# Two products instead of four for the row of maxima, a narrower last key tile, and another order of loads and sends

**Profile.** The page is one execution under the profiler, slowest core; times in us unless marked ns, Lnnn a source line. Parts: engine busy times, 40 slices in busy tenths (PEclk is TensorE's granted clock), DMA queues, the critical chain, the costliest instruction groups (busy, mean ns, idle before and its releaser), DMA issues.

```text
span 1138.2 us, 18246 instructions
## 1 busy us (share of the span) xinstructions
PE 1115.3 (98%) x6632; PEld 1025.8 (90%) x6633; DVE 500.1 (44%) x1038; ACT 408.9 (36%) x762; POOL 252.7 (22%) x326
## 2 busy tenths in 40 slices
PE   5999999999999999999999999999999999999998
PEld 5999999999889898989998999899999999999997
DVE  6556565768334343434343433544333333333222
ACT  5555555534223332323332333333223222222222
POOL 8566567721110101010101012510010100100000
PEclk9999999999999999999999999999999999999999
DMA  8888777534534343534343735511101110100000
GB/s 191 208 230 191 186 167 165 125 119 147 175 131 167 113 174 104 174 111 166 120 166 120 164 123 150 204 55 38 48 19 47 38 47 18 37 28 0 28 1 28
DMA packets 88703, 128.62 MB, mean 113 GB/s; under 512 B 33532, under 2 KB 43004, under 8 KB 88640
## 3 DMA queue, kind: packets, MB, share of 16 engines
q1 hardware_dynamic: 76128, 96.06, 29.5%
q0 software_dynamic: 7280, 21.77, 6.5%
q10 hardware_dynamic: 5232, 9.96, 3.0%
HBM read 87.52 MB, written 31.06 MB: 104 GB/s over the span
## 4 chain that ended last, share of the span: by engine, by line
PE 96%; DVE 3%; ACT 1%; issue 1%; DVEq 0%; ACTq 0%
PE bank L1551 25%; PE bank L1553 24%; PE bank L1552 24%; PE bank L1669 9%; PE bank L1585 3%; PE bank L1651 2%; PE bank L1650 2%; PE bank L1715 2%; PE bank L1598 2%; PE bank L1630 1%; PE bank L1847 1%; DVE negmax L1129 1%; PE bank L1618 0%; DVE k_aux L1089 0%; ACT xth L933 0%
## 5 line engine op out<-in xcount | busy, mean ns | idle before, releaser
L1522 DVE SCALAR_TENSOR_TENSOR gg<-tt,bank 128x384 f32<-128x384 f32 x96 | 53.2, 554 | 198.6 <-ACT tt L1059 198.6
L1059 ACT ACTIVATE tt<-bank 128x384 f32<-128x384 f32 x96 | 47.2, 492 | 229.1 <-PE bank L1553 227.5
L1669 PE MATMUL bank<-v_aug,ex 128*128 128x128 f32 x960 | 129.3, 277 | 0.0
L1669 PEld LDWEIGHTS bank<-v_aug,ex 128*128 128x128 f32 x960 | 121.8, 192 | 2.3
L1129 DVE TENSOR_REDUCE negmax<-bank 128x1 fp32r<-128x576 f32 (+4 forms) x160 | 83.5, 540 | 82.3 <-PE bank L1585 79.5
L773 POOL DMA_INDIRECT xg<-x_rows,idx x37 | 35.2, 952 | 321.7 <-DVE xtl L1392 313.1
L892 ACT ACTIVATE ex<-bank 128x448 f32<-128x448 f32 (+2 forms) x128 | 61.0, 502 | 84.9 <-PE bank L1651 84.9
L1398 DVE SCALAR_TENSOR_TENSOR ht1l<-bank,ht1h 128x384 fp32r<-128x384 f32 (+1 forms) x64 | 31.4, 490 | 119.5 <-ACT ht1h L937 119.4
L1398 DVE SCALAR_TENSOR_TENSOR ht0l<-bank,ht0h 128x384 fp32r<-128x384 f32 (+1 forms) x64 | 31.4, 490 | 111.9 <-ACT ht0h L937 109.7
L937 ACT ACTIVATE ht1h<-bank 128x384 fp32r<-128x384 f32 (+1 forms) x64 | 28.0, 438 | 145.5 <-PE bank L1553 145.5
L1551 PE MATMUL bank<-xth,wa 128*128 128x256 f32 (+1 forms) x252 | 78.2, 310 | 1.6 <-issue 1.1
(11 more groups left out here) (234 smaller groups left out, 2918.1 us busy)
## 6 DMA issues: line engine op xcount, KB each, us to landing
stage<-in_moe_w SPq DMA_DIRECT2D x64, 512.0 KB, 3.9
y_slots<-gb SPq DMA_DIRECT2D x42, 256.0 KB, 3.8
k_raw<-in_k_t SPq DMA_DIRECT2D x30, 288.0 KB, 5.2
y_slots<-ybuf ACTq DMA_DIRECT2D x15, 512.0 KB, 3.6
v_tr<-in_v_t SPq DMA_DIRECT2D x16, 288.0 KB, 5.2
q_raw<-in_q_t SPq DMA_DIRECT2D x15, 288.0 KB, 4.1
k_aux<-k_hl SPq DMA_DIRECT2D x30, 144.0 KB, 2.9
q_lh<-q_aux SPq DMA_DIRECT2D x30, 144.0 KB, 3.4
```

The lines of the kernel that those rows point to most:

```text
L1059: a.activation(tt[:], bank[:, 3 + f % 4, 0:T2], ACT.Relu, bias=0.5, scale=1.0 / 6.0).then_inc(relu_ready, 1)
L1522: d.scalar_tensor_tensor(out=gg[f % 2][:], in0=tt[:], scalar=1.0, in1=bank[:, 3 + f % 4, 0:T2], op0=ALU.min, op1=ALU.mult).then_inc(g_read ...
L1669: last = t_.matmul(bank[:, O_BANK + i, t * ON:t * ON + WN], ex[h % 2][:, at:at + P], v_all[pair % 2][:, v_at:v_at + WN], start=c == 0, sto ...
```

**Timings so far.**

| what | value |
|---|---|
| median of 3 runs | 1139.55 us (1139.35 to 1140.58) |
| profiled execution, its own time | 1140.0 us |
| span in its profile | 1138.2 us |
| PE busy (products) | 1115.3 us, 98% of the span, 6632 instructions |
| PEld busy (weight loads, beside the products) | 1025.8 us, 90% |
| DVE (VectorE) busy | 500.1 us, 44% |
| ACT (ScalarE) busy | 408.9 us, 36% |
| POOL (GpSimd) busy | 252.7 us, 22% |
| granted TensorE clock | full in every slice |
| PE's share of the chain that ended last | 96% |

**Computes.**

```python
def _attn_ref(q, k, v):
    B, H, S, D = q.shape                      # 4, 8, 576, 64
    scores = np.matmul(q, k.transpose(0, 1, 3, 2)) / np.sqrt(D)
    pos = np.arange(S)
    mask = (pos[:, None] // 64) >= (pos[None, :] // 64)
    scores = np.where(mask, scores, -1000000000.0)
    scores = scores - np.max(scores, axis=-1, keepdims=True)
    attn = np.exp(scores)
    attn = attn / (np.sum(attn, axis=-1, keepdims=True) + 1e-09)
    return np.matmul(attn, v)

def _moe_ref(x, w_gate, w_noise, noise, w1, w2):   # x [2304, 512], 8 experts, F = 1024
    noisy = x @ w_gate + np.log1p(np.exp(x @ w_noise)) * noise
    top2, top2_w = ...                        # the two best experts and their softmax
    for e in range(E):
        ...
        out[mask] += top2_w[mask, k, None] * (np.maximum(x[mask] @ w1[e], 0.0) @ w2[e])

def _moe2_ref(x, w_in, w_out):                # d_ff = 2048
    h = x @ w_in
    return (h * np.clip(h + 3.0, 0.0, 6.0) / 6.0) @ w_out
```

**Change tried.**

`max_row` makes two products instead of four: two tiles' maxima lie in one product, in columns 96 and 64, and tile 4's in column 32 of the first. The row is put together by three copies of ScalarE instead of two. From head 3 on, scores of key tile 4 are made for its 64 keys instead of 128, and the last product of the outputs reads 64 rows. Of the outputs of tile 2, the first product comes ahead of the maxima of tile 3. SyncE loads v ahead of the copies of parts. GpSimd sends the first batch's ten groups of token numbers in two bursts of five, at heads 21 and 24, instead of two at each of heads 23 to 27, and waits for them after the split of weights of that head (the second batch's stay at heads 28 to 31).

```diff
--- before.py
+++ after.py
@@ -155,7 +155,9 @@
         v_tr = [sb(att, f"v_tr{i}", [P, SP_], F32) for i in range(2)]
         gates = sb(att, "gates", [P, DC, WN], F32)
         gate_raw = sb(att, "gate_raw", [P, DC, G2], F32)
-        negmax = [sb(att, f"negmax{i}", [P, FULL, MROW + 2], F32R) for i in range(2)]
+
+        negmax = [sb(att, f"negmax{i}", [P, 2, MROW + 2], F32R) for i in range(2)]
+        MAX_AT = [(0, MROW), (0, BLK), (1, MROW), (1, BLK), (0, BLK // 2)]
         ident_r = sb(att, "ident_r", [P, P], F32R)
         rsum = sb(att, "rsum", [P, 2, NT], F32)
         head_lg = sb(att, "head_lg", [P, NT, G2], F32)
@@ -374,7 +376,9 @@
         HOT_AT = (30, 31)
 
         IN_FRONT = 2
-        SEND_AT = [STEP_AT[0][8] + 4, STEP_AT[0][8] + 4 + NT]
+
+        SEND_AT = {STEP_AT[0][8] + 2: range(NT), STEP_AT[0][8] + 5: range(NT, NK)}
+        SEND_FROM = STEP_AT[1][8] + 1
 
         FIRST_AT = (5, 6, 7, 9)
 
@@ -537,16 +541,16 @@
                                  ).then_inc(noise_loaded[b], 16)
 
             for h in range(2, BH):
+                pair = h // 2
+                if h >= 6 and h % 2 == 0:
+                    load_v(pair - 1)
                 copy_parts(h)
-                pair = h // 2
                 if h == 3:
                     load_v(1)
                 if h % 2 == 0:
                     if pair + 1 < PAIRS:
                         load_qk(pair + 1)
                         load_vt(pair + 1)
-                    if h >= 6:
-                        load_v(pair - 1)
                 elif h >= 7:
                     store_x(pair - 3)
                 if h % H == 7:
@@ -757,16 +761,18 @@
 
             for h in range(4, BH):
                 low_parts(h)
-                for b, at in enumerate(SEND_AT):
-                    if at <= h < at + NT:
-                        send(b, (2 * (h - at), 2 * (h - at) + 1))
+                if h in SEND_AT:
+                    send(0, SEND_AT[h])
+                if h >= SEND_FROM:
+                    send(1, (2 * (h - SEND_FROM), 2 * (h - SEND_FROM) + 1))
                 if h >= 6 and h % 3 == 0 and (h - 6) // 3 < WPE:
                     split((h - 6) // 3)
-                for b, at in enumerate(SEND_AT):
-                    if at <= h < min(at + NT, BH - 1):
-
-                        pool.wait_ge(tokens_sent, 16 * NK * b + 32 * (h - at + 1))
-            send(1, range(2 * (BH - SEND_AT[1]), NK))
+
+                if h in SEND_AT:
+                    pool.wait_ge(tokens_sent, 16 * SEND_AT[h][-1] + 16)
+                if SEND_FROM <= h < BH - 1:
+                    pool.wait_ge(tokens_sent, 16 * NK + 32 * (h - SEND_FROM + 1))
+            send(1, range(2 * (BH - SEND_FROM), NK))
 
             def gather(cols, j, known=N):
 
@@ -879,8 +885,12 @@
 
                 r = h % RING
                 act.wait_ge(row_out, h + 1)
-                a.activation(q_aux[MROW:MROW + 1, r, 0:512], bank[MROW:MROW + 1, ROW_BANK, :], ACT.Copy)
-                a.activation(q_aux[MROW:MROW + 1, r, 512:S], bank[BLK:BLK + 1, ROW_BANK, 0:BLK], ACT.Copy
+
+                row = q_aux[MROW:MROW + 1, r, 0:FULL * P].rearrange("p (n i q) -> p n i q", n=2, i=2)
+                for i, at in enumerate((MROW, BLK)):
+                    a.activation(row[:, :, i, :], bank[at:at + 1, ROW_BANK, 0:2 * P].rearrange("p (n q) -> p n q", n=2),
+                                 ACT.Copy)
+                a.activation(q_aux[MROW:MROW + 1, r, FULL * P:S], bank[BLK // 2:BLK // 2 + 1, ROW_BANK, 0:BLK], ACT.Copy
                              ).then_inc(row_placed, 1)
 
             def exps(h):
@@ -1125,8 +1135,8 @@
                 dve.wait_ge(max_ready, 4 * h + n + 1)
                 if n == 0 and h >= 2:
                     dve.wait_ge(row_out, h - 1)
-                at = (t, MROW) if t < FULL else (0, BLK)
-                d.reduce_max(negmax[h % 2][:, at[0], at[1]:at[1] + 1], max_view(t), AX.X, negate=True).then_inc(max_done, 1)
+                n, at = MAX_AT[t]
+                d.reduce_max(negmax[h % 2][:, n, at:at + 1], max_view(t), AX.X, negate=True).then_inc(max_done, 1)
 
             def v_gates(pair):
 
@@ -1626,8 +1636,8 @@
                     pe.wait_ge(row_placed, h)
                 else:
                     pe.wait_ge(ident_ready, 1)
-                for t in range(FULL):
-                    last = t_.matmul(bank[0:MROW + 2, ROW_BANK, t * P:(t + 1) * P], negmax[h % 2][:, t, :],
+                for n in range(2):
+                    last = t_.matmul(bank[0:MROW + 2, ROW_BANK, n * P:(n + 1) * P], negmax[h % 2][:, n, :],
                                      ident_r[:], start=True, stop=True)
                 last.then_inc(row_out, 1)
 
@@ -1646,13 +1656,15 @@
                         pe.wait_ge(exp_done, 4 * h + n - 2)
                     for c, q0, q1 in ST_PIECES[n]:
                         at = ex_at(c, q0)
-                        view, keys = st_view(h, n, at, at + q1 - q0), slice(c * P, (c + 1) * P)
+
+                        m = P if c < FULL or h < 3 else BLK
+                        view, keys = st_view(h, n, at, at + q1 - q0)[0:m], slice(c * P, c * P + m)
                         t_.matmul(view, k_hl[:, r, keys], q_lh[:, r, q0:q1], start=True, stop=False)
                         last = t_.matmul(view, k_aux[0:MROW + 1, r, keys], q_aux[0:MROW + 1, r, q0:q1],
                                          start=False, stop=True)
                     last.then_inc(st_ready, 1)
 
-            def outputs(h, tiles):
+            def outputs(h, tiles, part=None):
 
                 pair, i = h // 2, h % 2
                 for t in tiles:
@@ -1664,10 +1676,10 @@
                         if h >= 2:
                             pe.wait_ge(o_done, h - 1)
                     pe.wait_ge(exp_done, 4 * h + (1, 2, 3, 4, 4)[t])
-                    for c in range(t + 1):
-                        at, v_at = ex_at(c, t * P), (i * NT + c) * ON
-                        last = t_.matmul(bank[:, O_BANK + i, t * ON:t * ON + WN], ex[h % 2][:, at:at + P],
-                                         v_all[pair % 2][:, v_at:v_at + WN], start=c == 0, stop=c == t)
+                    for c in range(*part or (0, t + 1)):
+                        at, v_at, keys = ex_at(c, t * P), (i * NT + c) * ON, P if c < FULL else BLK
+                        last = t_.matmul(bank[:, O_BANK + i, t * ON:t * ON + WN], ex[h % 2][0:keys, at:at + P],
+                                         v_all[pair % 2][0:keys, v_at:v_at + WN], start=c == 0, stop=c == t)
                 if t == FULL:
                     last.then_inc(pv_ready, 1)
 
@@ -1680,10 +1692,11 @@
                     max_row(h + 1)
                 if out_:
                     outputs(h, (0, 1))
+                    outputs(h, (2,), (0, 1))
                 if more:
                     maxima(h + 2, (3,))
                 if out_:
-                    outputs(h, (2,))
+                    outputs(h, (2,), (1, 3))
                 if now:
                     scores(h + 1, (0,))
                 if h == BH - 2:
```

**After the run.** The kernel needs nearly the same time, 0.22% more.

The changed kernel takes 1141.78 us (median of 15 runs, 1140.6 to 1142.31) against 1139.0 us for the kernel before, run beside it 15 times; the ratio is 1.0022, with a 95% interval of 1.0015 to 1.0029. It is slower by 2.5 us by the ratio, where 6.5 us faster was forecast. The profiled execution has a span of 1140.4 us.

A forecast was written before the change was run, and what follows sets the result against it. The prediction took TensorE, its number of products and how closely they follow, to bound attention; 5.8 + 1.7 - 1.0 = 6.5 us faster gave 1133.0 us, range 1129.0 to 1137.5 us.

The forecast's parts named there:

- keeps its columns, so I count nothing: Each head's last output product, cut to 64 rows: claimed to keep its columns, so no time was counted.
- Two products instead of four: Each head's turning of the maxima on TensorE: span falls from 0.49 to 0.31 us, 0.18 us a head, 5.8 us over 32.
- 169.91 busy us in 170 us: TensorE in attention, 30 to 200 us: has work nearly throughout, so its products count and other engines wait for it.
- The split of the third output tile: Outputs of each head's third tile: splitting them, like loading v first, was claimed to give next to nothing.
- The narrower scores: Last key tile, 29 heads: two score products load 64 columns instead of 128, 0.03 us less each, 1.7 us in all.
- The third copy: ScalarE's copies for a row of maxima: three take perhaps 0.25 us more, hidden before the scores begin.
- GpSimd's bursts: Five sends in a row on GpSimd: claimed to fall in its slack, with low parts made almost three heads ahead.
- The 1 us to give back after 200 us: After 200 us, VectorE up to 85% busy and TensorE already waiting for its maxima: about 1 us of saving lost.
- a risk otherwise: Sends before a split hold back GpSimd twice, making low parts or q and k late: about 1143 us; slower, chance 0.04.

**Why the prediction was wrong.**

- **The main cause.** The change also makes each head's last output product read 64 rows of weights and of v instead of 128, and that costs more than all the rest saves. With 128 rows put back and everything else of the change kept, the kernel took 1130.02 us instead of 1141.78 us, 11.8 us less; with the 64 rows alone, the kernel before went from 1138.84 to 1149.24 us. The prediction said that this product "keeps its columns, so I count nothing". That is the step that failed: it priced a product by its columns alone, gave the 64 rows no price, and they cost 11.8 us. The profile after shows how: the group of ten output instructions lasts 1.49 us where it lasted 1.30 us, and the products behind it start another 0.2 us later.
- **What the 64 rows do.** Among 128-row products a weight load starts 3 ns after the product ahead of it starts, and so lies under it. The load of the 64-row weights started 0.20 us after the product ahead of it, the second 64-row product came 213 ns after the first instead of 112 ns, and the 96-row maxima behind started after 202 ns instead of 31 ns. With 96 rows instead of 64 the kernel took 1130.5 us, and a steady pair of heads 13.50 us against 13.51 us with 128 rows, so it is not that the number of rows changes at all. The Trainium skill, TensorEngine Tiling (Array Packing), section Tiling Modes, lists 64 x 128 among the modes of the array and says that changing the mode drains the engine. By that rule the gaps into and out of the 64-row pair (205 and 202 ns) are drains, and the trace agrees with it in these two. The same list has 128 x 64, and there the trace does not bear the rule out if the shape of a product sets the mode: the products of scores with 64 columns start 178 ns behind a wide product (182 ns with 128 columns), 62 ns apart, and 64 ns ahead of the next. The 213 ns inside the pair are no change of mode either. The Trainium skill, TensorE: Matmul & The Clock Gate, section Part 3: Packing small matmuls, says that a weight load overlaps running products only when its row group is another one. For full-row products this trace shows the opposite, with the load 3 ns behind the start of the product, and the measurement decides; inside the 64-row pair the second load starts later, 0.107 us behind the first product, but still within the 322 ns that the profile gives such a product. No run here shows which mode the array was in. That 64 rows cost this time is shown; that it is a drain is one reading and not shown.
- **Two products instead of four: right in size, wrong in mechanism.** The forecast was 0.18 us a head, 5.8 us, from groups of 0.49 and 0.31 us. The gaps do shrink by 0.17 us a head. But done alone on the kernel before it gained nothing (1139.86 us, ratio 1.0004 with an interval of 0.9994 to 1.0014). The maxima of tile 3 wait until VectorE has reduced tile 4, and they started 0.06 us after that reduction ended, before and after the edit alike; TensorE just came to the wait 0.17 us sooner. The prediction took TensorE's 169.91 busy us in 170 us for a sign that nothing holds it; a wait at every head hid in that number.
- **The split of the third output tile: worth far more than "next to nothing".** It is the step that turns the saving into time. One output product moved ahead of that wait, alone, gave 1.9 us (1136.75 us); together with the two products it gave 6.1 us (1132.54 us). The 0.17 us of the two products and the 0.05 us of the old wait would make 7 us over 32 heads.
- **The narrower scores: too large.** Two products a head at 0.03 us each were forecast, 1.7 us in all. The start of the second short product stayed where it was, 62 ns after the first (60 ns before), and the gap behind it fell from 112 to 64 ns (means), which alone is 1.4 us over 29 heads. But the wide scores that follow became 14 and 9 ns slower, in every kernel with the narrow scores and in none without. What is left is about 0.025 us a head, some 0.7 us in all. That fits the steady pair of heads, 13.55 us without the narrow scores and 13.51 us with them. They were not run by themselves, and for the slower wide scores no run gives a reason.
- **The third copy and GpSimd's bursts: right that they cost nothing.** The kernel with all of these and 128 rows is the fastest of all, 8.8 us below the kernel before. The third copy ended 0.38 us before the scores began.
- **The 1 us to give back after 200 us: it did not come.** In the kernel before TensorE idled 0.9 us between 200 and 210 us, and in the changed one not at all; its listed waits for VectorE's maxima went from 4.5 to 3.4 us.
- **What stays open.** From the kernel with the two products and the moved one (1132.54 us) to the one with all but the 64 rows (1130.02 us) there are 2.5 us. The narrower scores account for some 0.7 us. Most of the rest is in two heads: in the first kernel TensorE stops for 0.64 us at 147.7 us and for 1.13 us at 203.2 us, in the second at neither place. Both stops end when VectorE has reduced a tile of maxima, and this reduction came late, behind VectorE's small operations of the routing (which choose the experts). One of these (`lg<-lg,logits`, 128x40) took 0.77 and 0.76 us there and 0.20 us in the second kernel. In both slow cases GpSimd was at work on elements (weights or low parts); in the fast ones it was idle, as its sends came at other times. The kernel before shows the same, 0.70 and 0.72 us beside GpSimd's work, with stops of 0.33 and 1.15 us. So the new place of the sends, which the prediction took for free at best and for a risk otherwise, seems to be worth up to 1.8 us. That reading rests on the traces: the sends and the order of loading v were not taken apart, and the four executions of the first kernel scatter by 2.7 us.
- **The sum, term by term.** Forecast: 5.8 + 1.7 - 1.0 = 6.5 us faster. Measured: 6.1 us for the two products and the moved one, 2.5 us for scores, sends and loads together, -11.8 us for the rows: 3.2 us slower by this sum, and 2.5 us by the ratio of the runs. Without the rows the forecast of 6.5 us would have fallen short of the 8.8 us measured, and would have come near it partly by luck: the two products' saving needed the moved product, which it priced at next to nothing.

**What to carry to other kernels.**

Reading rows of zeros up to 96 or 128 cost nothing here, and trimming a product to exactly 64 rows cost 0.37 us each time one stood alone among full ones. Where an engine issues such products back to back, compare in a trace of either form how long after the product ahead the weight load starts, before any shape is trimmed. And before work is taken off a full engine, look for the next instruction behind it that is held by another engine: if it starts right at the end of that engine's work (here 0.06 us after a reduction), the saving is only real when other work is moved into the gap. An engine at 99.9% busy can hide this, because products overlap. The waits of the weight loads show it when it is long (9.1 us in 33 waits here); the 55 ns a head of the kernel before show only when the product's start is set beside the reduction's end.

**What the runs showed of the hardware that was not expected.**

- A product with 64 rows of weights among ones with 128 starts 205 ns after the one ahead of it, its twin 213 ns later and the next 96-row product 202 ns later, against 112, 112 and 31 ns with 128 rows. With 96 rows there is no such cost (1130.5 against 1130.02 us).
- A product with 64 columns of weights and 97 or 128 rows shows none of this: two of them start 62 ns apart, as two with 128 columns do at 60 ns, and the product behind follows after 64 ns in the mean instead of 112 ns.
- One small operation of VectorE (`lg<-lg,logits`, 128x40) runs four times in each of the eight traces. In the 23 cases without work of GpSimd beside it, it took 0.20 us. In the nine with GpSimd at work on elements it took 0.69 to 0.77 us.
